# Twelve half-size weight pieces on GpSimd behind its list, and the last two chunks on VectorE, in a fused attention and expert kernel

**Trace summary.** How to read it: one execution, slowest core, us unless ns; L and a number is a source line. 1 busy time by engine, 2 the same in 40 slices (tenths; PEclk the granted TensorE clock), 3 DMA queues, 4 the chain that set the end, 5 groups by cost and what they waited for, 6 DMA issues and landing times.

```text
span 781.0 us, 11911 instructions
## 1 busy us (share of the span) xinstructions
PE 733.8 (94%) x4460; PEld 622.2 (80%) x4460; DVE 457.3 (59%) x768; ACT 345.4 (44%) x529; POOL 216.2 (28%) x183
## 2 busy tenths in 40 slices
PE   4899999999999996699999999999999999999996
PEld 3677777777777764599999999978888888888885
DVE  5668778787888788476666667843443224222221
ACT  2455656666555653145544444633333223232222
POOL 3247666566767662421100100000000100020002
PEclk9899999999999999599999999999999999999999
DMA  5774445444544301865567744530000100010001
GB/s 114 203 194 109 115 105 122 100 112 101 121 106 108 87 21 28 272 198 193 191 213 240 242 166 180 194 111 1 0 1 1 54 1 1 0 55 1 0 1 54
DMA packets 67482, 80.34 MB, mean 103 GB/s; under 512 B 41660, under 2 KB 44756, under 8 KB 66932
## 3 DMA queue, kind: packets, MB, share of 16 engines
q1 hardware_dynamic: 62420, 69.33, 30.4%
q0 software_dynamic: 2240, 7.34, 3.0%
q10 hardware_dynamic: 2784, 3.18, 1.1%
HBM read 56.53 MB, written 9.45 MB: 84 GB/s over the span
## 4 chain that ended last, share of the span: by engine, by line
PE 79%; DVE 10%; issue 4%; ACT 3%; DMA 2%; POOL 1%; SPq 0%; POOLq 0%; DVEq 0%; ACTq 0%
PE score_ps L1562 11%; PE score_ps L1563 11%; PE score_ps L1564 11%; PE out_pair L1562 7%; PE out_pair L1564 7%; PE out_pair L1563 7%; PE score_ps L1383 3%; PE out_pair L1457 3%; DVE rowmax L993 2%; PE out_pair L1436 2%; PE prep_ps L1369 2%; ACT probs L772 2%; PE out_pair L1438 2%; PE out_pair L1437 2%; PE score_ps L1420 2%
## 5 line engine op out<-in xcount | busy, mean ns | idle before, releaser
L677 POOL TENSOR_TENSOR probs_lo<-probs,probs_hi 128x768 fp32r<-128x768 f32 x60 | 108.9, 1848 | 105.9 <-ACT probs_hi L776 105.9
L1323 DVE SCALAR_TENSOR_TENSOR y_all<-y_all,out_pair 128x512 f32<-128x512 f32 x48 | 33.0, 688 | 139.9 <-ACT y_all L906 139.9
L1202 DVE TENSOR_TENSOR w_lo<-w_raw,w_hi 128x1024 fp32r<-128x1024 f32 x72 | 87.7, 1221 | 20.1 <-ACT w_hi L786 20.1
L993 DVE TENSOR_REDUCE rowmax<-score_ps 128x1 f32<-128x768 f32 x96 | 88.7, 951 | 14.6 <-PE score_ps L1383 14.1
L906 ACT ACTIVATE y_all<-out_pair,three 128x512 f32<-128x512 f32 x48 | 33.1, 689 | 141.2 <-PE out_pair L1564 141.2
L746 POOL DMA_INDIRECT out<-y_all,target_i x12 | 11.9, 989 | 290.9 <-ACT y_all L921 289.0
L786 ACT ACTIVATE w_hi<-w_raw 128x1024 fp32r<-128x1024 f32 (+1 forms) x80 | 81.6, 1054 | 0.4 <-issue 0.4
L1562 PE MATMUL out_pair<-yT_hi,w_hi 128*128 128x512 f32 x192 | 75.5, 393 | 2.1 <-DVE yT_lo L1263 2.1
L1562 PE MATMUL score_ps<-w_hi,h_hi 128*128 128x512 f32 x192 | 75.1, 391 | 1.0 <-DVE h_lo L1330 0.8
L1564 PE MATMUL out_pair<-yT_hi,w_lo 128*128 128x512 f32 x192 | 75.4, 393 | 0.0
L1563 PE MATMUL out_pair<-yT_lo,w_hi 128*128 128x512 f32 x192 | 75.3, 392 | 0.0
(11 more groups left out here) (225 smaller groups left out, 1715.9 us busy)
## 6 DMA issues: line engine op xcount, KB each, us to landing
w_raw<-in_moe_w SPq DMA_DIRECT2D x32, 1024.0 KB, 7.9
w_raw<-in_moe_w_in SPq DMA_DIRECT2D x4, 1024.0 KB, 5.8
w_raw<-in_moe_w_out SPq DMA_DIRECT2D x4, 1024.0 KB, 7.3
qk_raw<-in_q SPq DMA_DIRECT2D x16, 192.0 KB, 3.5
qk_raw<-in_k SPq DMA_DIRECT2D x16, 192.0 KB, 3.5
v_raw<-in_v SPq DMA_DIRECT2D x16, 192.0 KB, 2.4
k_pair<-q_ext SPq DMA_DIRECT2D x16, 192.0 KB, 3.0
k_pair<-qk_lo SPq DMA_DIRECT2D x16, 192.0 KB, 3.3
```

Source lines behind the costliest of these rows:

```text
L677: g.tensor_tensor(probs_lo[:, kc, 0:S], probs[:, kc, 0:S], probs_hi[:, kc, 0:S].bitcast(F32), ALU.subtract).then_inc(lo_done_p, 1)
L993: v.reduce_max(rowmax[:, h.side, c:c + 1], score_ps[c % 2][:, 0:S], AX.X).then_inc(max_taken, 1)
L1202: return v.tensor_tensor(w_lo[side][:, cols], w_raw[side][:, cols], w_hi[side][:, cols].bitcast(F32), ALU.subtract)
```

**Old kernel.**

| what | value |
| --- | --- |
| time, median of 3 runs | 782.23 us (781.52 to 784.68) |
| the profiled execution's own time | 782.72 us |
| its span in the trace | 781.0 us |
| TensorE matmul busy | 733.8 us, 94% |
| VectorE busy | 457.3 us, 59% |
| ScalarE busy | 345.4 us, 44% |
| GpSimd busy | 216.2 us, 28% |
| chain that ended last, by engine | PE 79%, DVE 10%, issue 4%, ACT 3% |
| VectorE idle before line 1181, released by TensorE's turning back of the last head | 2.49 us |
| VectorE idle before line 1197, the first low part of the first expert's inputs | 2.25 us |

**Reference program.**

```python
# attention, for each of the 16 heads
mask = q_bucket[:, :, :, None] == k_bucket[:, :, None, :]
scores = scale * np.matmul(q, k.transpose(0, 1, 3, 2))
scores = np.where(mask, scores, -1000000000.0)
scores = scores - np.max(scores, axis=-1, keepdims=True)
attn = np.exp(scores)
attn = attn / (np.sum(attn, axis=-1, keepdims=True) + 1e-09)
out = np.matmul(attn, v)
...
# experts: each token goes to the one with the largest logit, up to a capacity
logits = x @ w_gate
expert_idx = np.argmax(logits, axis=1)
...
h = np.maximum(np.einsum('ecd,edf->ecf', disp, w1), 0.0)
y = np.einsum('ecf,efd->ecd', h, w2)
...
# dense gated layer
h = x @ w_in
g = h * np.clip(h + 3.0, 0.0, 6.0) / 6.0
return g @ w_out
```

**Modification.** ScalarE makes the high part of the first six chunks in twelve pieces of 512 columns, one in each head from 2 to 13, and GpSimd makes the low part of each piece one head later, in heads 3 to 14. GpSimd's piece moves from the front of its list for the head to the end of it, and waits for VectorE's `find_alone` of the same head. The high parts of the last two chunks stay on ScalarE in head 14; their low parts, which GpSimd made in and right after the last head, go to VectorE, one before and one behind the splitting of the first expert's inputs. GpSimd's `blend_mean(LAST.prev())` now also waits for VectorE's six low parts of the last head's probabilities.

```diff
+    PIECES = 12
+    PIECE = CC // 2
+    BY_DVE = CHUNKS - PIECES * PIECE // CC
...
-            def first_low(c):
-
-                pool.wait_ge(whi_done, c + 1)
-                cols = bass.ds(c * CC, CC)
+            def first_low(i, h):
+
+                pool.wait_ge(first_hi, i + 1)
+                pool.wait_ge(f_step, h.i + 1)
+                cols = bass.ds(i * PIECE, PIECE)
                 g.tensor_tensor(w_lo[0][:, cols], w_raw[0][:, cols], w_hi[0][:, cols].bitcast(F32),
                                 ALU.subtract).then_inc(first_lo, 1)
...
             def head(h, first=False, second=False, last=False, spare=None):
-                if spare:
-                    spare()
                 if not first:
                     for kc in range(BY_V, C):
                         low_probs(h.prev(), kc)
...
                 if last:
                     sum_last_v()
+                if spare:
+                    spare()
...
             with pool.Fori(1, HEADS // 2 - 1) as turn:
-                head(Head(turn, 1), spare=lambda: first_low(turn - 1))
-                head(Head(turn + 1, 0))
-            head(LAST, last=True, spare=lambda: first_low(CHUNKS - 2))
-            first_low(CHUNKS - 1)
+                head(Head(turn, 1), spare=lambda: first_low(turn * 2 - 2, Head(turn, 1)))
+                head(Head(turn + 1, 0), spare=lambda: first_low(turn * 2 - 1, Head(turn + 1, 0)))
+            head(LAST, last=True)
+            pool.wait_ge(lo_done_v, LAST.i * BY_V + C)
             blend_mean(LAST.prev())
...
+            def first_high(i):
+                cols = bass.ds(i * PIECE, PIECE)
+                a.activation(w_hi[0][:, cols], w_raw[0][:, cols], ACT.Copy).then_inc(first_hi, 1)
...
             with act.Fori(1, HEADS // 2 - 1) as turn:
-                head(Head(turn, 0), spare=lambda: high_parts(0, turn - 1))
+                head(Head(turn, 0), spare=lambda: first_high(turn * 2 - 2))
                 clear_piece(turn * 2 - 2)
-                head(Head(turn, 1))
+                head(Head(turn, 1), spare=lambda: first_high(turn * 2 - 1))
                 clear_piece(turn * 2 - 1)
...
+            chunk_lo(0, 0, CHUNKS - 2)
             for j in range(DC):
                 turned_lo(0, 0, j)
+            chunk_lo(0, 0, CHUNKS - 1)
             for e in range(E - 1):
                 expert(e, e % 2)
...
-            pe.wait_ge(first_lo, CHUNKS)
+            pe.wait_ge(first_lo, PIECES)
```

More of the change, by code:

```diff
@@ L370, in hashed_attention_moe_kernel @@
         first_lo = sem("first_lo")
+        first_hi = sem("first_hi")
         wlo_done = sem("wlo_done")
@@ L952, in places @@
             def places():
-                for free, count in ((out_read, 2), (h_lo_done, HB), (wlo_done, CHUNKS)):
+                for free, count in ((out_read, 2), (h_lo_done, HB), (whi_done, CHUNKS - BY_DVE), (wlo_done, CHUNKS - BY_DVE)):
                     v.memset(lmax[:, 0:1], 0.0).then_inc(free, count)
```

**Estimate beforehand.** TensorE, GpSimd's four low parts and ScalarE's exponentials set the head; behind the last scores TensorE waits for VectorE's splitting. Only the end gains: 782.23 - 2.4 = 779.8 us, range 778.2 to 782.2 us.

**Outcome.** The kernel now needs 0.5% less time.

The changed kernel took 779.55 us (median of 11 executions, 777.99 to 780.75), the kernel before in the same measurement 783.81 us (11 executions, 779.91 to 785.48). The ratio is 0.995 with a 95% interval of 0.9936 to 0.9964: 3.9 us less by the ratio. The profiled execution took 779.55 us.

The account below looks back on a forecast made before the run.

Parts of the forecast that it names:

- The pieces in the heads should change nothing: Twelve heads with a weight piece: half pieces of about 1.2 us begin after `find_alone`; no gain and no loss expected.
- The feared loss of 0.4 us in each of twelve heads: Strongest way to a slower kernel: a piece beside VectorE's normalising in every head holds each by 0.4 us, giving 784.6 us.
- At the end 2.5 us of VectorE's time are lost, and TensorE waits for them: Behind the last scores: two split pairs take 5.43 us, should take 2.94; the following chain should begin about 2.4 us earlier.
- GpSimd's blend, moved behind the splits, is still in time: End of attention: the blend moves behind the splits but should be ready for VectorE, which idled 2.49 us before line 1181.
- VectorE's two added chunks fall in idle time: Before and behind the first expert's inputs: two chunks of about 1.2 us each should fall in VectorE's idle time.
- Everything later shifts along with it: After attention: all later work should shift along with the about 2.4 us gained at the end of attention.
- 782.23 - 2.4 = 779.8 us: Whole kernel: the time before less the gain at the end of attention; a gain of 0.3%, 0.86 chance of within 0.5%.

**Why the prediction was right, and what it left out.**

The main cause of the gain is that GpSimd no longer works beside VectorE while VectorE splits the last head's probabilities. From the flag of lone rows in the last head to the first use of its turned-back rows it is 13.83 us in place of 16.16, which is 2.33 us, and with only the end of attention changed, all heads as before, it is 13.81 us. In one measurement that kernel took 780.80 us and the whole change 780.14 us, against 782.24 us before: ratios 0.9977 (0.9962 to 0.9992) and 0.9975 (0.9958 to 0.9992).

- **The pieces in the heads should change nothing.** Right. With the pieces alone the kernel took 782.95 us, ratio 1.0005 (0.999 to 1.0021). The collision is gone, since the flag instruction takes 0.17 us in place of 2.32, and still a head takes 17.46 us, as before. What decides is not how long VectorE is held but what waits for it next. In a head without the collision it idles 1.38 us before it gets the turned-back rows; in one with it, it begins on them 2.23 us behind the flag in place of 1.56, and those 0.7 us vanished in later slack, since both kinds of head took 17.45 us. The feared loss of 0.4 us in each of twelve heads, from a piece beside VectorE's normalising, did not come.
- **At the end 2.5 us of VectorE's time are lost, and TensorE waits for them.** Right: 5.43 us between the first and the third cast became 2.93, and the path got 2.33 us shorter; the estimate was 2.4. Both of GpSimd's jobs count: with the blend alone beside the splits 1.34 us of the 2.33 came back, with the weight chunk alone 0.83.
- **GpSimd's blend, moved behind the splits, is still in time.** Right, with less slack than before. It now collides with the one-hot rows, which take 3.49 us in place of 1.91, and VectorE's idle time before the turned-back rows is 1.12 us where it was 2.49.
- **VectorE's two added chunks fall in idle time.** Right. The first starts as soon as the gates are summed, at 320.08 us, and VectorE idles another 1.10 us behind it, until ScalarE hands over the first expert's inputs; the second starts at 324.59 us, and VectorE idles 1.25 us behind it.
- **Everything later shifts along with it.** Not wholly. In the first pair of traces the changed kernel was 2.00 us early when attention ended and only 1.51 us early at the last rows of the experts. The 0.49 us went in the first expert, whose products began 1.97 us earlier while TensorE's clock rose from 1.2 to 2.4 GHz only about 0.9 us earlier. From the first use of the turned-back rows to the last rows of the experts it is 199.73 us before and 200.22 and 200.20 us in the two traces of the changed kernel; with the end alone changed it is 199.93 and 200.65 us. So 0.2 to 0.9 us are given back there, and the prediction put this at nothing.
- **782.23 - 2.4 = 779.8 us.** The time was 779.55 us, and that it came so near is in part luck. The start of the sum was the median of three executions; eleven put the kernel before at 783.81 us, 1.58 us more, and the difference of the medians was 4.26 us, 1.86 us more than the 2.4. The two errors nearly cancel. What the sum left out is that one profile of each kernel is one draw of TensorE's clock: of the 3.4 us between the first profiled pair, 1.88 us arose at the start of the dense layer, where the kernel before ran about 3 us at 1.2 GHz and the changed one did not; in a second trace of the changed kernel that stretch was there. The second measurement gave 2.1 us by the medians, and 2.0 us by the ratio of 0.9975, near the 2.4.

What stays open: why eleven executions of each in the first measurement stood 4.3 us apart by their medians and twelve against twenty-three in the second 2.1. The two intervals of the ratio (0.9936 to 0.9964, and 0.9958 to 0.9992) just overlap, at most one execution of a kernel in each measurement has a trace, and no run held the clock still. The mean granted clock of each execution is on record (but for those of the kernel before in the first measurement), and the times of one kernel go in groups with it: of 35 executions of the kernel before, the thirteen at 0.981 took 779.67 to 781.55 us, the six at 0.985 took 781.43 to 782.73 us, and the six at 0.984 took 783.80 to 784.77 us. (A higher mean does not go with a shorter time here; the mean leaves out slow stretches at the start, as told below.) So the median of eleven or twelve executions depends on how many of each group it has. That the rest of the 4.3 us is the clock was seen in the first pair of traces, and is not shown for the medians. Nor do the whole times settle the split of the 2.33 us: with the blend beside the splits the kernel took 783.31 us (ratio 1.0005, 0.9989 to 1.002), and with the chunk beside them 782.25 us (0.9997, 0.9982 to 1.0012), each by its ratio about 1 us above what the 0.9975 and its local loss would give, and by its median 1.6 to 2.1 us. That split rests on the traces, one of each kernel.

**What to carry to other kernels.**

Look first at who waits for the engine that is held: the same collision of VectorE with GpSimd cost nothing in seven heads, where VectorE went idle or had slack right after, and 2.3 us behind the last one, where TensorE waited for the splits (0.79 and 1.12 us). Move such work to the nearest idle gap of either engine, and expect the collision to reappear with the next instruction that stands beside it. For a difference of 2 us in 780, take the same instructions in both traces and compare the distances between them, and take a second trace of each before the rest of a difference is put down to the change.

**What the runs showed of the hardware.**

VectorE and GpSimd took turns by whole instructions. With only the chunk beside the splits, the chunk ran from 293.07 for 2.40 us, so to 295.47; VectorE's cast, issued at 294.34, takes 0.55 us when nothing runs beside it and ended at 295.89, 0.42 us behind the chunk. In the other direction GpSimd's addition takes 1.18 us in the changed kernel and 1.71 us where VectorE's low part of 0.96 us ran as it started. The Trainium skill, page "SBUF — State Buffer", section "SBUF: two separate sides", says that the pair of ports which the two engines share is held by the instruction that starts first, for the whole of it, and that an instruction of VectorE with two inputs in SBUF, the on-chip memory, is among those that need it. The traces agree: in the run with the blend beside the splits, the low part of a tile, with its two inputs, took 1.55 us in place of 0.96.

The granted clock fell to 0.50 behind a gap of TensorE of 2.05 us at the start of the dense layer, and not behind one of 1.73 us in the first trace of the changed kernel; the second trace of the same kernel shows the fall, behind 2.09 us. In the seven traces that have it the gap was 2.05 to 2.41 us. Such a stretch costs 1.2 to 1.6 us where TensorE sets the pace: the first gated block, twelve matmuls, took from 509.44 to 514.04 us before, 4.60 us, and from 507.61 to 510.65 us in the changed kernel, 3.04 us; in the other six traces it took 4.21 to 4.63 us.

The clock of the first microseconds is better read from the matmuls than from the column of the granted clock. At 20 us, in the first head, the windows of the changed kernel give 1.00, but its matmuls of 512 columns take 0.63 us, where the kernel before has 0.39 us in its trace:

```profile
20.19 0.63 PE L1379 MATMUL prep_ps<-qk_lo,proj_hi 128*64 128x512 f32 x1
```

All other traces too but that one of the kernel before have 0.63 us there. With it the changed kernel, though shorter, is 1.24 us late at the first head's flag of lone rows. At the second head's flag 0.45 us of it are left. In between, the score matmuls of 512 columns (two to a row, 0.84 us at the slow pace and 0.52 us at the fast one) stay slow until 32.0 us in the kernel before and until 31.0 us in the changed one, though the column gives 0.50 for the first and 1.00 for the second. At the last head's flag 0.33 us are left.
